# Dense layers in blocks of 2, 4, 4 and 2 token tiles, with ten tiles of attention inside the first block's steps

### What is the reference?

```python
# q, k, v: (2, 8, 768, 64); 8 memory keys; chunks of 32 with 16 to the left and 8 to the right
for c in range(nc):
    scores = scale * np.matmul(q_c, k_full.transpose(0, 1, 3, 2))
    a = np.exp(scores - np.max(scores, axis=-1, keepdims=True))
    a = a / (np.sum(a, axis=-1, keepdims=True) + 1e-09)
    out[:, :, c_start:c_end] = np.matmul(a, v_full)
x = attn_out.transpose(0, 2, 1, 3).reshape(1536, 512)

h = x @ w_in                                  # 512 -> 2048
x = (h * (1.0 / (1.0 + np.exp(-1.702 * h)))) @ w_out   # 2048 -> 512

logits = x @ w_gate                           # 8 experts
expert_idx = np.argmax(logits, axis=1)
for i in range(N):                            # disp: (8, 384, 512), slots in token order
    if counts[expert_idx[i]] < capacity:
        disp[expert_idx[i], counts[expert_idx[i]]] = x[i]
        counts[expert_idx[i]] += 1
h = np.maximum(np.einsum('ecd,edf->ecf', disp, w1), 0.0)   # 512 -> 1024
y = np.einsum('ecf,efd->ecd', h, w2)
out[i] = gate_w[i] * y[expert_idx[i], pos[i]]
```

### What does the change do?

The 12 tiles are now blocks of 2, 4, 4 and 2 tiles. Every block has 16 steps, so there are 64 steps instead of 48; in a 2-tile block a step has 12 hidden matmuls of 256 columns and 6 output matmuls of 512 columns. Slots 0 and 1 of attention stand alone; slots 2 to 11 each also hold one step of the first block. Twelve weight units instead of eight have a place of their own during attention, one loaded and split per slot. The buffers of attention, of the routing and of the experts' inputs are placed anew in SBUF, and scores, transposes and values share PSUM banks differently. The routing of a 4-tile block that falls into a 2-tile block is spread over every second step, and the last block's routing handles 2 tiles. The weights of the first expert are split in the last block's steps by the same rule (from `lead` on, one unit per step).

```diff
-    NBLK = NT // TB
+    TILES = [2, 4, 4, 2]
+    NBLK = len(TILES)
+    FIRST = [sum(TILES[:b]) for b in range(NBLK + 1)]
+    assert FIRST[NBLK] == NT and max(TILES) == TB
+    block_of = lambda t: max(b for b in range(NBLK) if FIRST[b] <= t)
...
-    EARLY = 8
-    EARLY_FROM = 9
-    AHEAD = 4
+    EARLY = 12
+    DENSE_FROM = 2
+    AHEAD = 2
...
-        score_bank, pT_bank, xT_bank = (bank[0:2], [bank[2], bank[5]]), bank[3:5], bank[6:8]
+        score_bank = lambda t: {1: bank[0:2], 2: bank[2:4]}.get(t, bank[4:6])
+        pT_bank = lambda t, g: bank[6 + (t + g) % 2]
+        xT_bank = lambda t: bank[6 + t % 2]
...
+        def free_at(u):
+
+            return NT - 2 if u == EARLY else NT
+
         def split_hi(act, u):
             act.wait_ge(s_raw[u % RING], 16 * (u // RING + 1))
-            if u == EARLY:
-                act.wait_ge(s_pv, NT)
+            if EARLY <= u < RING:
+                act.wait_ge(s_pv, free_at(u))
             act.activation(w_hi[u % RING][:, :], raw[u % RING][:, :], ACT.Copy).then_inc(s_whi, 1)
...
-        split_in_slot = {SPLIT_FROM + u: u for u in range(AHEAD)}
-        split_in_step = {u - AHEAD: u for u in range(AHEAD, U0)}
+        split_in_step = {u - AHEAD: u for u in range(EARLY, U0)}
         lead = STEPS - FT + 2
         split_in_step.update({lead + m: U0 + m for m in range(LAST_LEAD)})
...
+        def hook_in_step(i):
+
+            b, k = i // FT - 1, i % FT
+            if b < 0:
+                return None
+            if TILES[b + 1] == TB:
+                return b, k
+            return (b, (k + 1) // 2) if k % 2 or k == 0 else None
+
...
-            for t in range(NSLOT):
-                load_queries(t)
+            load_queries(0)
+            load_queries(1)
             load_values(0)
+            load_queries(2)
+            load_values(1)
             unit = 0
             for t in range(NSLOT, NT + NSLOT):
                 if t < NT:
                     load_queries(t)
-                if t - NSLOT + 1 < NT:
-                    load_values(t - NSLOT + 1)
-                if t >= EARLY_FROM and unit < EARLY:
-                    load_unit(unit)
-                    unit += 1
+                load_unit(unit)
+                unit += 1
+                if t - 1 < NT:
+                    load_values(t - 1)
             while unit < U0:
                 load_unit(unit)
...
             for t in range(-2, NT + 1):
+                i = t - DENSE_FROM
+                if t >= 1:
+                    x_high(t - 1)
                 if 0 <= t < NT:
                     copy_pT(t)
-                if 1 <= t <= NT:
-                    x_high(t - 1)
                 if t + 2 < NT:
                     exps(t + 2)
-                elif t == NT - 1:
-                    g_high(0)
-                if t in split_in_slot:
-                    split_hi(act, split_in_slot[t])
-                if t == NT - 2:
-                    tanh(0)
+                if 0 <= i and t < NT:
+                    tanh(i)
+                if t >= 1:
+                    split_hi(act, t - 1)
+                if 0 <= i and t < NT:
+                    g_high(i)

...
             for t in range(-3, NT + 1):
-                if 0 <= t + 1 < NT - 1:
+                i = t - DENSE_FROM
+                if t >= 1:
+                    x_low(t - 1)
+                if 0 <= t + 1 < NT:
                     inverse(t + 1)
-                if t == NT - 1:
-                    gated(0)
-                if t - 1 in split_in_slot and t < NT:
-                    split_lo(dve, split_in_slot[t - 1])
                 if t + 3 < NT:
                     mask_max(t + 3)
-                if 1 <= t <= NT:
-                    x_low(t - 1)
-                if t == NT - 3:
-                    inverse(NT - 1)
-                elif t == NT - 1:
-                    g_low(0)
-            split_lo(dve, split_in_slot[NT - 1])
+                if 0 <= i and t < NT:
+                    gated(i)
+                if t >= 1:
+                    split_lo(dve, t - 1)
+                if 0 <= i and t < NT:
+                    g_low(i)

...
             for t in range(NT):
-                transposes(t)
-                if t + 3 < NT:
+                i = t - DENSE_FROM
+                if i < 0:
+                    transposes(t)
                     scores(t + 3)
-                elif t >= NT - 2:
-                    dense_hidden(t - (NT - 2))
+                else:
+                    if t + 3 < NT:
+                        scores(t + 3)
+                    transposes(t)
+                    dense_hidden(i)
+                    if i:
+                        dense_outputs(i - 1)
                 values(t)
 
-            for i in range(STEPS):
-                if i >= 2:
-                    dense_hidden(i)
-                if i:
-                    dense_outputs(i - 1)
-                if i >= FT:
-                    hooks(i // FT - 1, i % FT)
+            for i in range(NT - DENSE_FROM, STEPS):
+                dense_hidden(i)
+                dense_outputs(i - 1)
+                if hook_in_step(i):
+                    hooks(*hook_in_step(i))
             dense_outputs(STEPS - 1)
             for n in range(8):
```

More of the change, by code:

```diff
@@ L93, in build @@
         ROWP = 520
-        x_size = [TB * ROWP * 4 + KT * TB * P * 4, 2 * KT * TB * P * 4, 2 * KT * TB * P * 4]
+        x_size = [2 * KT * n * P * 4 for n in TILES]
+        x_size[0] = max(x_size[0], TB * ROWP * 4)
         gx_at = x_at + sum(x_size)
@@ L99, in build @@
         assert EFT * GX_SIZE <= misc_at - gx_at
-        XB = [x_at, x_at + x_size[0], x_at + x_size[0] + x_size[1]]
+        XB = [x_at + sum(x_size[:b]) for b in range(NBLK)]
         top = [misc_at]
@@ L131, in build @@
[L131 to L144, removed]
@@ L145, in build, with placed @@
-        x_lo = [at(f"x_lo{b}", [P, KT, TB * P], F32R, XB[b] + KT * TB * P * 4) for b in range(NBLK)]
+        def placed(name, shape, offset):
+            size = 4
+            for n in shape[1:]:
+                size *= n
+            return at(name, shape, F32, offset), offset + size
+        o = late_at
+        tile_in = [None] * NSLOT
+        tile_in[0], o = placed("tile_in0", [P, ATT], o)
+        tile_in[2], o = placed("tile_in2", [P, ATT], o)
+        prob0, o = placed("prob0", [P, NBL, KEYS], o)
@@ L147, in build @@
+        assert o <= g_at, (o, g_at)
+        prob, masked, probT = [prob0, prob1], [masked0, masked1], [probT0, probT1]
+        empty_row = empty[:, :]
+        assert H % 2 == 0
+        x_hi = [at(f"x_hi{b}", [P, KT, TILES[b] * P], F32R, XB[b]) for b in range(NBLK)]
+        x_lo = [at(f"x_lo{b}", [P, KT, TILES[b] * P], F32R, XB[b] + KT * TILES[b] * P * 4)
+                for b in range(NBLK)]
         g32 = [at(f"g32_{i}", [P, TB * P], F32, g_at + i * 2048) for i in range(2)]
@@ L154, in build @@
         rows = at("rows", [P, TB, ROWP], F32, XB[0])
[L155 to L161, removed]
-        E_SIZE = 2 * KT * CAP * 4
[L165 to L172, removed]
+        y_at = [gx_at + 2 * KT * P * 4, gx_at + 4 * KT * P * 4]
+        y_hi = [at(f"y_hi{i}", [P, KT, P], F32R, a) for i, a in enumerate(y_at)]
+        y_lo = [at(f"y_lo{i}", [P, KT, P], F32R, a + KT * P * 4) for i, a in enumerate(y_at)]
+        y_buf = lambda j: j % 2
+        E_SIZE = 2 * KT * CAP * 4
+        zero_rows, o = placed("zero_rows", [P, DM], XB[1])
+        slot_rows, o = placed("slot_rows", [P, SLT, ROWP], o)
+        e_in = []
+        for i in range(2):
+            e_in.append(at(f"e_in{i}", [P, 2, KT, CAP], F32R, o))
+            o += E_SIZE
+        fold = at("fold", [HALF, DM], F32, o)
+        assert o + DM * 4 <= gx_at and XB[1] + DM * 4 <= XB[2]
         ident = misc("ident", [P, P])
@@ L464, in _ @@
                 pool.wait_ge(s_slot, b + 1)
-                for j in range(TB):
-                    t = b * TB + j
+                for j in range(TILES[b]):
+                    t = FIRST[b] + j
                     pool.indirect_dma_start(
@@ L641, in free_row @@
                 elif e == 0:
-                    act.wait_ge(s_scatter[NBLK - 1], 16 * TB)
+                    for b in (NBLK - 2, NBLK - 1):
+                        act.wait_ge(s_scatter[b], 16 * TILES[b])
                 return rows[:, r % TB, :]
@@ L782, in copy_rows @@
                 else:
[L783 to L786, removed]
+                    dve.wait_ge(s_scatter[b - 1], 16 * TILES[b - 1])
+                for j in range(1, TILES[b], 2):
+                    if j < TILES[b] - 1:
+                        dve.wait_ge(s_Ytile, ahead_of_last(b) + j + 1)
                     else:
@@ L839, in place @@
+                link(dve.tensor_scalar(gate[:, 0:n], gate[:, 0:n], 1e-9, None, ALU.add))
+                dve.reciprocal(rows[:, 0:n, DM], gate[:, 0:n])
+                dve.tensor_copy(rows[:, 0:n, DM + 1], token_of[:, FIRST[b]:FIRST[b + 1]])
             def place(b):
-                tiles = slice(b * TB, (b + 1) * TB)
```

(91 more changed lines are left out.)

179 lines of the change are left out of this document (89 added, 90 removed).

### What did one profiled run look like?

The page is one execution under the profiler, slowest core; times in us unless marked ns, Lnnn a source line. Parts: engine busy times, 40 slices in busy tenths (PEclk is TensorE's granted clock), DMA queues, the critical chain, the costliest instruction groups (busy, mean ns, idle before and its releaser), DMA issues.

```text
span 552.6 us, 8986 instructions
## 1 busy us (share of the span) xinstructions
PE 519.2 (94%) x3420; PEld 437.3 (79%) x3420; DVE 279.6 (51%) x535; ACT 222.6 (40%) x374; POOL 176.9 (32%) x207
## 2 busy tenths in 40 slices
PE   7986989999999999999999999779999999999992
PEld 7775778888888878888887887678989888798882
DVE  5985764544233343223556544516444477747850
ACT  2654653433222222222443344114646366765620
POOL 4875400000000002000000300202576488989941
PEclk9998899999999999999999999799999999999997
DMA  8999579600000002001222532236957196875100
GB/s 275 239 243 248 200 274 310 179 0 1 0 1 0 2 1 77 1 0 39 76 77 80 190 112 77 97 106 191 307 182 283 62 346 232 276 263 211 42 25 31
DMA packets 25835, 74.01 MB, mean 134 GB/s; under 512 B 5039, under 2 KB 5039, under 8 KB 25776
## 3 DMA queue, kind: packets, MB, share of 16 engines
q1 hardware_dynamic: 21504, 66.58, 38.2%
q0 software_dynamic: 3840, 6.32, 3.2%
q10 hardware_dynamic: 432, 0.33, 0.2%
HBM read 60.58 MB, written 18.91 MB: 144 GB/s over the span
## 4 chain that ended last, share of the span: by engine, by line
PE 77%; DMA 8%; DVE 5%; POOL 4%; issue 4%; ACT 1%; SPq 0%; POOLq 0%; DVEq 0%; ACTq 0%
PE bank L1059 11%; PE bank L1061 10%; PE bank L1060 10%; PE bank L1103 8%; PE bank L1104 8%; PE bank L1105 8%; DMA tile_in<-attention_tiles 5%; PE bank L1072 4%; PE bank L1273 3%; PE bank L1275 3%; PE bank L1274 3%; PE bank L1271 2%; PE bank L1074 2%; POOL w_lo L313 2%; PE bank L1239 1%
## 5 line engine op out<-in xcount | busy, mean ns | idle before, releaser
L467 POOL DMA_INDIRECT dispatched_rows<-rows,slot_idx x12 | 11.9, 992 | 281.5 <-issue 148.0
L313 POOL TENSOR_TENSOR w_lo<-raw,w_hi 128x256 fp32r<-128x256 f32 x100 | 85.5, 891 | 43.9 <-ACT w_hi L297 43.8
L754 DVE SCALAR_TENSOR_TENSOR g<-g,bank 128x512 f32<-128x512 f32 x48 | 33.0, 687 | 113.1 <-ACT g L543 113.1
L543 ACT ACTIVATE g<-bank 128x512 f32<-128x512 f32 x48 | 28.6, 597 | 135.3 <-PE bank L1061 135.3
L297 ACT ACTIVATE w_hi<-raw 128x1024 fp32r<-128x1024 f32 x80 | 82.8, 1052 | 0.1
L1103 PE MATMUL bank<-w_hi,g_hi 128*128 128x512 f32 x192 | 76.0, 396 | 1.5 <-issue 1.5
L1059 PE MATMUL bank<-x_hi,w_hi 128*128 128x512 f32 x192 | 76.7, 400 | 0.0
L1104 PE MATMUL bank<-w_lo,g_hi 128*128 128x512 f32 x192 | 75.8, 395 | 0.0
L1105 PE MATMUL bank<-w_hi,g_lo 128*128 128x512 f32 x192 | 75.8, 395 | 0.0
L1061 PE MATMUL bank<-x_hi,w_lo 128*128 128x512 f32 x192 | 75.6, 394 | 0.0
L1060 PE MATMUL bank<-x_lo,w_hi 128*128 128x512 f32 x192 | 75.4, 393 | 0.0
(11 more groups left out here) (118 smaller groups left out, 930.2 us busy)
## 6 DMA issues: line engine op xcount, KB each, us to landing
raw<-expert_units SPq DMA_DIRECT2D x64, 512.0 KB, 5.2
raw<-dense_units SPq DMA_DIRECT2D x16, 512.0 KB, 8.3
tile_in<-attention_tiles SPq DMA_DIRECT2D x12, 592.0 KB, 9.6
dispatched_rows<-empty SPq DMA_DIRECT2D x24, 257.0 KB, 12.3
slot_rows<-dispatched_rows SPq DMA_DIRECT2D x24, 257.0 KB, 4.1
tile_in<-attention_tiles SPq DMA_DIRECT2D x12, 384.0 KB, 8.1
out<-rows,e_token POOLq DMA_INDIRECT x24, 4.9
mask<-masks ACTq DMA_DIRECT2D x1, 288.0 KB, 4.8
```

What stands on the lines that cost most here:

```text
L313: last = engine.tensor_tensor(w_lo[u % RING][:, part], raw[u % RING][:, part], w_hi[u % RING][:, part].bitcast(F32), ALU.subtract)
L754: dve.scalar_tensor_tensor(g32[i % 2][:, :], g32[i % 2][:, :], 1.0, h_bank[i % 2][:, :], ALU.add, ALU.mult).then_inc(s_g, 1)
```

### How fast was the old version?

| what | value |
|---|---|
| median of 3 runs | 550.92 us (549.16 to 551.06) |
| the profiled execution: its own time | 554.34 us |
| its span in the profile | 552.6 us |
| TensorE busy | 519.2 us, 94% |
| VectorE busy | 279.6 us, 51% |
| ScalarE busy | 222.6 us, 40% |
| GpSimd busy | 176.9 us, 32% |
| chain that ended last | PE 77%, DMA 8%, DVE 5%, POOL 4%, issue 4%, ACT 1% |
| idle of TensorE before a scores matmul, for its tile's data | 9.0 us in 8 waits, the longest 2.9 us |

### What happened to the run time?

Change in run time: +4.4%.

| | before | changed |
|---|---|---|
| median, 4 runs each | 550.99 us (549.16 to 551.88) | 575.10 us (573.32 to 576.28) |
| ratio, 95% interval | | 1.0439 (1.0399 to 1.0479) |
| span of the profiled execution | 552.6 us | 572.3 us |
| TensorE busy | 519.2 us, 94% | 524.6 us, 92% |
| VectorE busy | 279.6 us, 51% | 290.5 us, 51% |

The spans divide well into four stages: up to the end of attention (before: up to the start of the steady dense stream), the dense stream, the last block's routing up to the first expert matmul, and the experts. First the windows of the kernel before (length, busy per engine with instruction counts, granted clock, DMA share, GB/s), then those of the changed one.

The account below looks back on a forecast made before the run. It took TensorE to bound the dense stage, DMA and VectorE the attention ahead of it. Terms -1 (dense work), +6 (last-block stalls) and -3.5 (smaller last routing) gave about +1.5 us: 552.5 us, range 543 to 563.

Parts of the forecast that it names:

- -1 us for the dense work: Dense stage, attention included: predicted to end at 344 us, as before (345); entered in the sum as -1.
- +6 us of stalls in the last block: Last block: VectorE splitting, gated values and hooks in 2.8 us steps, and unit landing, were expected to stall about 6 us.
- -3.5 us for a smaller last routing: Exposed routing after the dense stage: 2 tiles instead of 4 give back 3 to 4 us, held back by fixed warming matmuls.
- the landing of expert weights: Last block: a unit released by one step and split in the next takes 5.2 us to land; steps last 2.8 us.
- attention with dense steps inside: Attention slots: with a half step, a split and gated values, they take about 6.7 us instead of 4.4.
- the end of attention: Attention: slot 2 starts near 24 us and slot 11 ends near 88.
- the last three slots: Later attention slots, without scores: 5.3 us each.
- The end of the dense stage: Dense stage: ends at 344 us, as before (345), with about 6 us of last-block stalls counted separately.
- 256 us were forecast behind attention: Dense work after attention: 18 us left of block 0, 176 for two full blocks, 45 for the last, 17 of hooks.
- Halved hidden matmuls: Dense stage: halved hidden matmuls cost up to 2 us, included in the 344 us end.

### Why was the prediction wrong?

The measured outcome is 575.1 us against 551.0. Of the 19.7 us between the two profiles, 12.2 lie in the stretch of the last block's routing, 6.6 ahead of it and 1.0 behind it. The main cause: the last block has only 16 steps of 2.8 us, the routing of the block in front of it is spread over all of them, its four scatters start when the dense work is over, and the last block's own rows may not be copied until they have landed, since both use one buffer. TensorE stood still for 11.5 us. With a buffer of its own for the last block's rows and nothing else changed, the kernel took 562.8 us (ratio 1.027 instead of 1.044). That is 9 us by the ratios and 12 by the medians, of 24; the rest is several smaller costs.

**The forecast of about no change, 552.5 us with 563 as the upper bound, was wrong** because its account of the last block had work in it but not this wait. Its sum was -1 us for the dense work, +6 us of stalls in the last block and -3.5 us for a smaller last routing; the wait for the scatters, 11.5 us, was no term of it. For the last block it counted VectorE's time per step and the landing of expert weights. It left out that the same shortening moves the end of the neighbour's routing, and did not follow the semaphore from the copy of rows back to the scatters: 4.8 us from the slot indices to the start of the fourth scatter (352.3 to 357.1) and 5.4 us of landing, both to be read in the profile before (scatters 1.28 us apart, 4.8 us from the last one's start to its landing). Routing done in steps 0 to 8 of the last block instead of every second step, in the same buffers, brought 566.0 us (ratio 1.031), which shows that the spread is what put the scatters past the end.

**That the smaller last routing gives back 3 to 4 us** was wrong too in the changed kernel. After the wait it took from 363.2 to 391.0 us, 27.8 us, as long as the whole stretch for 4 tiles before (27.35). The parts are these.

- From the first row transposes to the start of the warming matmuls it took 9.8 us, as before with 4 tiles (344.7 to 354.7). With a buffer of its own for the rows, 2 tiles took 9.1 us: half the tiles hardly shorten this part.
- After 11.5 us of standing still TensorE ran at the lower clock. The granted clock was 0.50 from 360 to 367 us, which is the 1.2 GHz level, although TensorE worked again from 363.2, and the logits' matmuls started 0.105 us apart against 0.060 before. The Trainium skill, "TensorE: Matmul & The Clock Gate", part 1 on the clock gate, says that the array runs at half rate after idling; the granted clock agrees. The price was small here, 0.7 us: the 9.8 against the 9.1.
- A fixed run of 80 warming matmuls ended at 384.7 us, after the rows had landed at 382.4. The prediction had named that run but gave it too little weight. With the rows' own buffer and 20 fewer warming matmuls the time was 558.9 us and the stretch 24.6 us, 2.8 less than before. The same cut in the kernel before gained nothing (551.1 us, ratio 1.002).
- Ahead of the first expert matmul TensorE was idle 3.2 us with no releaser shown, against 1.6 us behind VectorE before. With the shorter run it was 1.6 us again. What it waited for stays open, and so does whether the shorter run removed it.

**Where it was right: attention with dense steps inside.** Slots were forecast at 6.7 us and took 6.75, since VectorE is full (9.71 of 10 us) and so is TensorE; the end of attention was forecast at 88 us and came at 91.7. The forecast gave the last three slots 5.3 us each, and they took 18.8 us together: in them TensorE waited 3.5 us for a PSUM bank that transposes now share with the values (6.0 us over all slots). With other banks for their transposes these slots took 15.6 us, and the time went from 558.9 to 555.4 us (ratio 1.018 to 1.008). TensorE's idle time up to the end of attention is 12.5 us of 92, against 14.2 of 72.8 before: the interleave removed hardly any in sum, because waits for tiles fell from 9.0 to 4.4 us while 6.0 us of waits on banks came up. It still is worth having in this layout: with dense steps only from slot 9 the kernel took 588.0 us. There the idle time in the slots also lowered TensorE's granted clock, to 0.88 on average between 30 and 86 us, while with the interleave it was 1.00.

**The end of the dense stage** was forecast at 344 us plus 6 us of stalls, and came at 351.5. The dense work itself was sized well: 256 us were forecast behind attention, and 351.5 less 91.7 less 3.6 us of stalls leaves 256.2. That the sum came within 2 us of the end is partly luck, since attention ended 3.7 us late and the stalls were 2.4 us fewer. The 6.6 us over before can be estimated from the traces. Halved hidden matmuls: 384 at 0.120 us for 192 at 0.229, 2.1 us. Stalls after 92 us: 3.6 us, not 6. The routing of 10 instead of 8 tiles inside the stream: before, 272.1 us less 1,128 matmuls at 0.229 leaves 13.8 us for 8 tiles, so 3.5 us for two more. Less idle time: -1.7 us. Less time at the low clock: 0.95 of 72.8 us against 0.98 of 92 us, -1.8 us. Together 5.7 us, so about 1 us isn't accounted for.

**The stalls** were put down to VectorE's splits and to weights landing late, and forecast at 6 us; TensorE waited 3.6 us. Moving six of the splits to GpSimd took the ratio from 1.0093 (1.0062 to 1.0125) to 1.0023 (0.9992 to 1.0055), but in the profiles only 1.7 us of 4.1 are won in the dense stage; 2.5 us are won in the experts' stage, where the granted clock began at 1.00 instead of 0.67. So VectorE's splits are shown as a cause of part of the stalls. Late weights were no cause of note: ScalarE waited for them 0.3 us in the last block.

With all these repairs (own rows, fewer warming matmuls, other banks, six splits moved, routing not spread, units asked for later) the new order takes 550.4 us, ratio 1.002 (0.999 to 1.006). So smaller first and last blocks, in this arrangement, neither gain nor lose more than the noise: what they save at the two ends they pay in halved matmuls, in routing drawn into the stream and in fuller VectorE steps. This last balance is argued from rows, not shown by a run; that no better arrangement exists isn't shown either.

### What carries over to other kernels?

When a stage is shortened, follow what is hidden inside it, not only what runs in it: a chain of fixed length (here slot indices, four scatters, landing, over 10 us) that ended unseen in a long block comes out at the end of a short one, and a buffer shared by neighbours turns it into a wait for the whole core. Before counting on a shorter tail, look for anything in it with a fixed length, such as a run of warming matmuls, that will hold the end where it was. A resource freed by one wait (DMA) is soon taken by the next (a PSUM bank, VectorE), so sum the idle time of the bounding engine before and after rather than the waits removed. And read the granted clock beside the idle time: a slot with a wait in it can cost more than the wait, since the matmuls behind it may run at the lower clock (1.54 us of scores took 2.61).

### What did the runs show of the hardware?

- At the full granted clock a matmul of 256 columns with 128x128 weights of four bytes started 0.120 us after the one before, one of 512 columns 0.229 us: two of 256 take 5% more than one of 512.
- TensorE's granted clock was 0.50 after the standstill of 11.5 us and in parts of the attention slots that had no dense step but a wait of 1.8 to 2.1 us each; it was 1.00 from 30 us to the end of attention where dense steps filled the slots. 32 matmuls of scores took 2.61 us at 0.50 against 1.54 at 1.00.
- The experts' stage took 179.7 to 180.4 us where the granted clock was 1.00 in its first 5 us (the kernel before and the two with splits moved to GpSimd among them), 181.3 to 182.6 where it was 0.66 or 0.67, and 182.8 to 183.4 where it was 0.50.
- An indirect scatter of 128 rows of 2 KB occupies GpSimd 0.97 us, follows the one before after 1.28 us, and lands 5.4 us after its start when it is the last of four, 4.8 us in the kernel before.
- The idle time without a releaser ahead of the first expert matmul was 3.2 us in the changed kernel, 4.4 us with a buffer of its own for the last rows and 4.2 us with unspread routing. No such wait was listed in the kernel before, with 20 fewer warming matmuls, or with dense steps from slot 9 only. What TensorE waited for there stays open.
